# Fused attention and two expert layers: attention scores as fp32 products on half of the array's rows per head, and w3 times w_out formed behind the attention loop

**Trace summary.** How to read it: one execution, slowest core, us unless ns; L and a number is a source line. 1 busy time by engine, 2 the same in 40 slices (tenths; PEclk the granted TensorE clock), 3 DMA queues, 4 the chain that set the end, 5 groups by cost and what they waited for, 6 DMA issues and landing times.

```text
span 857.9 us, 14455 instructions
## 1 busy us (share of the span) xinstructions
PE 803.1 (94%) x4264; PEld 648.0 (76%) x4265; DVE 370.7 (43%) x1000; ACT 253.1 (29%) x629; POOL 183.8 (21%) x196
## 2 busy tenths in 40 slices
PE   3899899899899789999999999899999999999996
PEld 3566566566565378888888887798989999899994
DVE  6677576677667255454545455212121121211110
ACT  4777576677642222000000020321211212121120
POOL 7010101001015806200000062522221222222121
PEclk9999899999999899999999999999999999999999
DMA  6533224225125763300000034301001010100000
GB/s 144 122 76 82 64 61 104 50 65 134 33 75 183 225 232 114 121 24 24 14 23 24 24 112 134 99 1 74 1 31 44 1 73 0 61 12 12 25 1 37
DMA packets 80591, 58.76 MB, mean 68 GB/s; under 512 B 64544, under 2 KB 66208, under 8 KB 80544
## 3 DMA queue, kind: packets, MB, share of 16 engines
q1 hardware_dynamic: 72288, 34.04, 14.9%
q10 hardware_dynamic: 5344, 14.68, 5.2%
q0 software_dynamic: 2912, 9.48, 3.0%
HBM read 42.68 MB, written 11.57 MB: 63 GB/s over the span
## 4 chain that ended last, share of the span: by engine, by line
PE 75%; issue 7%; DVE 7%; ACT 4%; POOL 3%; DMA 1%; DVEq 0%; ACTq 0%; SPq 0%; POOLq 0%
PE bank L1154 13%; PE bank L1156 13%; PE bank L1155 13%; PE bank L1472 8%; PE bank L1474 8%; PE bank L1473 8%; PE bank L1225 3%; POOL x_sorted L495 3%; PE bank L1187 2%; PE bank L1205 2%; PE bank L1383 2%; ACT prob L608 1%; ACT kT1hi L586 1%; DVE kT0lo L796 1%; DVE kT1lo L796 1%
## 5 line engine op out<-in xcount | busy, mean ns | idle before, releaser
L1472 PE MATMUL bank<-yT_hi,wall 128*128 128x384 f32 x384 | 128.4, 334 | 1.9 <-DVE yT_lo L1122 1.9
L1474 PE MATMUL bank<-yT_hi,wall 128*128 128x384 f32 x384 | 128.3, 334 | 0.0
L1473 PE MATMUL bank<-yT_lo,wall 128*128 128x384 f32 x384 | 128.3, 334 | 0.0
L1131 DVE TENSOR_TENSOR ab_sb<-a_sb,bank 128x384 f32<-128x384 f32 x48 | 26.6, 554 | 173.9 <-PE bank L1474 173.9
L500 POOL TENSOR_TENSOR wall<-stage,wall 128x2048 fp32r<-128x2048 f32 (+1 forms) x10 | 46.0, 4608 | 207.8 <-ACT wall L717 153.7
L608 ACT ACTIVATE prob<-neg_s,neg_max 128x256 f32<-128x256 f32 (+2 forms) x160 | 74.2, 466 | 40.7 <-DVE neg_max L867 40.3
L523 POOL TENSOR_TENSOR abT_lo<-ab_sb,abT_hi 128x384 fp32r<-128x384 f32 x48 | 48.7, 1015 | 142.6 <-ACT abT_hi L742 142.6
L738 ACT ACTIVATE a_sb<-bank 128x384 f32<-128x384 f32 x48 | 23.6, 492 | 174.1 <-PE bank L1474 174.1
L1472 PEld LDWEIGHTS bank<-yT_hi,wall 128*128 128x128 f32 x384 | 72.1, 188 | 2.3 <-issue 2.1
L1473 PEld LDWEIGHTS bank<-yT_lo,wall 128*128 128x128 f32 x384 | 72.1, 188 | 0.2
L1474 PEld LDWEIGHTS bank<-yT_hi,wall 128*128 128x128 f32 x384 | 72.1, 188 | 0.0
(11 more groups left out here) (222 smaller groups left out, 1458.6 us busy)
## 6 DMA issues: line engine op xcount, KB each, us to landing
stage<-in_moe_w ACTq DMA_DIRECT2D x12, 1024.0 KB, 5.9
x_cur<-x_sorted SPq DMA_DIRECT2D x28, 256.0 KB, 2.7
q_raw<-in_q SPq DMA_DIRECT2D x32, 144.0 KB, 3.3
k_raw<-in_k SPq DMA_DIRECT2D x32, 144.0 KB, 3.3
v_sb<-in_v SPq DMA_DIRECT2D x32, 128.0 KB, 2.3
y_cur<-y_sb SPq DMA_DIRECT2D x5, 768.0 KB, 3.6
late_w<-in_moe_w SPq DMA_DIRECT2D x5, 512.0 KB, 5.4
wout_sb<-in_moe_w_out SPq DMA_DIRECT2D x2, 1024.0 KB, 7.0
```

What stands on the lines that cost most here:

```text
L1131: dve.tensor_tensor(ab_sb[f % 2], a_sb[f % 2], bank[2 + f % 2][:, 0:BN], ALU.mult).then_inc(ab_ready, 1)
L1472: pe.matmul(dst, wall[:, at:at + P], yT_hi[:, kc, :], start=(kc == 0), stop=False)
L1473: pe.matmul(dst, wall[:, at:at + P], yT_lo[:, kc, :], start=False, stop=False)
L1474: ins = pe.matmul(dst, wall[:, at + LO:at + LO + P], yT_hi[:, kc, :], start=False, stop=(kc == KC - 1))
```

**Old kernel.**

| | us |
|---|---|
| median of 3 executions | 859.95 (859.31 to 860.08) |
| profiled execution, span | 857.9 |
| TensorE busy in the span | 803.1 (94%) |
| VectorE / ScalarE / GpSimd busy | 370.7 / 253.1 / 183.8 |
| TensorE busy from 100 to 140 us (attention loop) | 39.39 of 40 |
| VectorE, ScalarE busy from 100 to 140 us | 29.44, 27.75 |
| two starts of the output rows' product L1225 in the loop | 130.10, 144.01 |
| TensorE busy from 290 to 310 us (end of the routing) | 12.42 of 20, granted clock 0.83 |

**Reference program.**

```python
# q, k, v: (4, 8, 576, 64) fp32; window 128
scores = scale * np.matmul(q, k.transpose(0, 1, 3, 2))
scores = np.where((rel >= 0) & (rel < window), scores + bias[None], -1000000000.0)
attn = softmax(scores)                                     # 1e-9 added to the sum
x = np.matmul(attn, v).transpose(0, 2, 1, 3).reshape(2304, 512)

logits = x @ w_gate + modality_bias[modality_id]           # 8 experts
e_idx = np.argmax(logits, axis=1); gate_w = probs[arange, e_idx]
out[mask] = gate_w[mask, None] * (np.maximum(x[mask] @ w1[e], 0.0) @ w2[e])   # per expert

h = (out @ m_w1) * (out @ m_w2) @ w3                       # w3: 1024 x 1024
return (h @ w_out).astype(np.float32)                      # w_out: 1024 x 512
```

**Modification.** Scores: q and k are evacuated from PSUM once each, as fp32 (q on ScalarE, k on VectorE), and not split. Each head's score tile is one fp32 product, whose contraction of 64 takes half of the array's rows, into a bank of its own. The tail of P x V moves from bank 5 to the end of bank 7, and TensorE waits for the evacuation of k ahead of the last P x V step. All eight row blocks of w3 x w_out come behind the loop; the loop has none.

```diff
+        def score_bank(i, j, h):
+            return (bank[0], bank[1], bank[3], bank[5])[(i + j) % 2 * 2 + h]
+        o_tail = bank[7][:, 512 - TAIL:512]
...
-            def high_qT(p, j):
+            def evac_qT(p, j):
                 act.wait_ge(qT_psum, p + 1)
-                dst = qT[j][0].rearrange("c (p r) -> c r p", r=RPP)
+                dst = qT[j][:, 0:S].rearrange("c (p r) -> c r p", r=RPP)
                 for n in range(2):
                     ins = act.activation(dst[:, n * 3:n * 3 + 3, :], bank[6 + n][:, 0:288].rearrange("c (r p) -> c r p", r=3), ACT.Copy)
-                ins.then_inc(qT_hi_done, 1)
-
-            def high_kT(p, j, first_bank):
...
+                ins.then_inc(qT_ready, 1)
...
-                    if i == 2 and not is_last:
-                        high_kT(p + 1, 1 - j, 6)
...
-                    if i == 4 and quarter and quarter[1] == 3:
-                        w34_rows_out(quarter[0])
...
-            def low_qT(p, j):
...
-            def low_kT(p, j, first_bank):
-                dve.wait_ge(kT_hi_done, p + 1)
...
+            def evac_kT(p, j, first_bank):
+                dve.wait_ge(kT_psum, p + 1)
+                dst = kT[j].rearrange("c (p r) -> c r p", r=RPP)
                 for n in range(2):
...
+                    ins = dve.tensor_copy(dst[:, n * 3:n * 3 + 3, :], bank[first_bank + n][:, 0:288].rearrange("c (r p) -> c r p", r=3))
                 ins.then_inc(kT_ready, 1)
...
-                    if i == 1 and quarter:
-                        evac_w3T(p)
...
-                    if i == 1 and not is_last:
-                        low_qT(p + 1, 1 - j)
                     if i == 3 and not is_last:
-                        low_kT(p + 1, 1 - j, 6)
+                        evac_kT(p + 1, 1 - j, 6)
...
-                dst = bank[(i + j) % 2][0:rows, 0:2 * nk].rearrange("p (h c) -> p h c", h=2)
-                q_hi, q_lo = [part[:, i * P:i * P + rows] for part in qT[j]]
-                k_hi, k_lo = [part[:, :, k0:k0 + nk] for part in kT[j]]
-                three(dst, q_hi, q_lo, k_hi, k_lo, True, True).then_inc(s_psum, 1)
+                for h in range(2):
+                    heads = slice(h * D, (h + 1) * D)
+                    ins = pe.matmul(score_bank(i, j, h)[:, 0:nk], qT[j][heads, i * P:(i + 1) * P], kT[j][heads, k0:k0 + nk],
+                                    start=True, stop=True)
+                ins.then_inc(s_psum, 1)
...
-                    if i in (2, 3) and quarter:
-                        times_wout(p, quarter, i - 2)
-
-                    if i == 0 and quarter:
-                        pe.wait_ge(normed, p)
-                        past_wait(pe)
-                        transpose_w3(half, j)
...
                     elif not is_first:
+                        if i == 2 and not is_last:
+                            pe.wait_ge(kT_ready, p + 2)
+                        elif i == 2:
+                            pe.wait_ge(normed, p)
                         prob_v(p - 1, None, 1 - j, QT - 3 + i)
...
                     if i == 3 and not is_first:
-                        if is_last:
-                            pe.wait_ge(normed, p)
-                        else:
-                            pe.wait_ge(kT_ready, p + 2)
-                        rows_and_logits(p - 1, quarter[1] if quarter else (p - 1) % HP)
+                        rows_and_logits(p - 1, col)
...
-            late_transpose(3)
-            late_times_wout(2, range(FC))
-            late_transpose(4)
-            late_times_wout(3, range(FC))
+            for g in range(3, FC):
+                late_transpose(g)
+                late_times_wout(g - 1, range(FC))
...
-            late_times_wout(4, range(0, 6))
+            late_times_wout(FC - 1, range(0, 6))
             transpose_sx(0, 0, 0)
-            late_times_wout(4, range(6, FC))
+            late_times_wout(FC - 1, range(6, FC))
```

More of the change, by code:

```diff
@@ L46, in attention_moe_kernel @@
     BLOCKS = NT // BT
-    EARLY = PAIRS // 4 - 1
     LATE_BUFS = 4
-    QC = F // P // 4
     ROUNDS = STEPS + STEPS % 2
@@ L110, in attention_moe_kernel @@
     a2 = Region(R_STAGE)
-    qT = [[a2(f"qT{j}{part}", [P, S], F32R) for part in ("hi", "lo")] for j in range(2)]
-    kT = [[a(f"kT{j}{part}", [P, 2, S], F32R) for part in ("hi", "lo")] for j in range(2)]
+    qT = [a2(f"qT{j}", [P, QT * P]) for j in range(2)]
+    kT = [a(f"kT{j}", [P, S]) for j in range(2)]
     prob = [a(f"prob{j}", [P, 2 * P]) for j in range(UNITS)]
@@ L128, in attention_moe_kernel @@
     wout_sb = o("wout_sb", [P, FC, DM])
[L129 to L132, removed]
+    late_w3 = [o(f"late_w3{j}", [P, F]) for j in range(LATE_BUFS)]
     late_w3T = [o(f"late_w3T{j}", [P, FC, P]) for j in range(2)]
@@ L135, in attention_moe_kernel @@
     neg_s = [o(f"neg_s{j}", [P, 2 * P]) for j in range(5)]
-    after_bias = Region(o.at)
     bias = o("bias", [P, H * 2 * P])
-    late_w3 += [after_bias(f"late_w3{j}", [P, F]) for j in range(2, LATE_BUFS)]
-    assert after_bias.at <= o.at
     rel = o("rel", [P, 2 * P])
@@ L225, in attention_moe_kernel @@
         waits_passed = sem("waits_passed")
-        qT_psum, qT_hi_done, qT_ready, kT_zeroed, kT_psum, kT_hi_done, kT_ready = map(
-            sem, ("qT_psum", "qT_hi_done", "qT_ready", "kT_zeroed", "kT_psum", "kT_hi_done", "kT_ready"))
+        qT_psum, qT_ready, pads_set, kT_psum, kT_ready = map(
+            sem, ("qT_psum", "qT_ready", "pads_set", "kT_psum", "kT_ready"))
         s_psum, neg_ready, prob_ready, probT_psum, pv_done = map(
@@ L238, in attention_moe_kernel @@
             sem, ("slots_ready", "experts_ready", "tables_ready", "scattered", "meta_ld", "gates_ready", "y_cleared"))
[L240 to L243, removed]
+        wout_ld = sem("wout_ld")
         late_T_psum, late_T_ready, late_psum, late_ready = map(sem, ("late_T_psum", "late_T_ready", "late_psum", "late_ready"))
@@ L279, in all_pairs @@
                 for n in range(1, 5):
-                    one_pair(it * 4 + n, it * 2 + n // 2, n % 2, (it, n - 1), False, False)
+                    one_pair(it * 4 + n, it * 2 + n // 2, n % 2, (n - 1) % HP, False, False)
             for p in range(PAIRS - 3, PAIRS):
-                one_pair(p, p // 2, p % 2, None, False, p == PAIRS - 1)
+                one_pair(p, p // 2, p % 2, (p - 1) % HP, False, p == PAIRS - 1)
+        def score_bank(i, j, h):
+            return (bank[0], bank[1], bank[3], bank[5])[(i + j) % 2 * 2 + h]
+        o_tail = bank[7][:, 512 - TAIL:512]
         def late_T_bank(g, half):
@@ L288, in late_bank @@
         def late_bank(g):
-            return bank[7] if g == FC - EARLY - 1 else bank[2 + g % 2]
+            return bank[7] if g == FC - 1 else bank[2 + g % 2]
         block = ctx.enter_context(nc.Block())
@@ L309, in load_v @@
                                  vh[:, (QT - 1) * P:S, :].rearrange("o p d -> p (o d)")).then_inc(v_ld[j], 16)
-            def load_w3(blk, m):
-                sp.dma_start(w3_part[1 - m % 2], w3_rows[:, ds(blk, 1), m * QC * P:(m + 1) * QC * P].rearrange("p o g -> p (o g)")) \
-                  .then_inc(w3_ld[1 - m % 2], 16)
             def load_wout(j):
                 half = FC // 2
-                sp.dma_start(wout_sb[:, j * half:(j + 1) * half, :], wout_rows[:, j * half:(j + 1) * half, :]).then_inc(wout_ld[j], 16)
+                sp.dma_start(wout_sb[:, j * half:(j + 1) * half, :], wout_rows[:, j * half:(j + 1) * half, :]).then_inc(wout_ld, 16)
             load_qk(0, 0)
@@ L322, in _ @@
             load_qk(1, 1)
-            load_w3(0, 0)
-            load_wout(0)
             load_v(1, 1)
@@ L336, in load_late @@
             def load_late(g):
-                sp.dma_start(late_w3[g % LATE_BUFS], w3_rows[:, EARLY + g, :]).then_inc(late_ld[g % LATE_BUFS], 16)
+                sp.dma_start(late_w3[g % LATE_BUFS], w3_rows[:, g, :]).then_inc(late_ld[g % LATE_BUFS], 16)
             def next_qk(p, j):
@@ L350, in _ @@
             next_qk(2, 0)
-            load_wout(1)
             next_qk(3, 1)
@@ L356, in _ @@
                     next_v(p, n % 2)
-                    if n < 3:
-                        load_w3(it, n + 1)
-                    else:
-                        load_w3(it + 1, 0)
                     next_qk(p + 2, n % 2)
[L362 to L367, removed]
+            load_wout(0)
+            load_wout(1)
+            for g in range(LATE_BUFS):
+                load_late(g)
             next_v(PAIRS - 2, 0)
@@ L372, in store_late @@
                 sp.wait_ge(late_ready, g + 1)
[L373 to L378, removed]
+                sp.dma_start(w34_rows[:, g, :], late_out[g % 2]).then_inc(late_st[g % 2], 16)
+            for g in range(LATE_BUFS, FC):
                 sp.wait_ge(late_T_psum, g - LATE_BUFS + 1)
                 load_late(g)
-            for g in range(FC - EARLY - 2):
-                store_late(g)
+                store_late(g - LATE_BUFS)
             sp.wait_ge(scattered, 16 * CB)
@@ L394, in _ @@
             load_x(1, 1)
```

(80 more changed lines are left out.)

**Predicted.** No engine was taken as full: a chain through all of them, via k's transposes and evacuation, sets the 13.91 us pair. 859.95 + 16.2 (w3 behind the loop) - 4.5 (loop) - 2.5 (start) = 869 us, range 851 to 885.

**Effect.** Change in run time: +2.7%.

The changed kernel takes 883.55 us (median of 4, 880.49 to 884.75) against 859.86 before: a ratio of 1.0273, with a 95% interval of 1.025 to 1.0296. It is slower by 23.7 us where the prediction had 9. The profiled execution took 880.49 us and has a span of 878.4 us, 20.5 more than the span before; the other executions were 2 to 4 us longer than the profiled one, which the trace can't explain.

The account below looks back on a forecast made before the run.

Parts of the forecast that it names:

- the length of a pair: Attention loop: following the order of the pair with measured durations gives 13.6 us, against 13.91 before.
- the wait: Attention loop: TensorE waits for the whole k evacuation one step earlier, ahead of P·V, some 2.2 us idle.
- the two score products that overlap on row halves: Attention loop scores: if halves by rows overlap, a score tile costs about 0.6 instead of 0.9 us.
- The term for the loop: Attention loop: the shorter pair gives back only some 0.3 x 15 = 4.5 us.
- no engine is full in the loop: Attention loop: no single engine is full; a chain through all of them sets the 13.91 us pair.
- The start: Ahead of the attention loop: the shorter start gives back some 2.5 us.
- The move of w3 x w_out behind the loop: Behind the loop: three more w3 chunks, 23.2 us; 6.0 fill a wait, perhaps 1 comes back; net +16.2.
- the wait for k would be mostly hidden: Attention loop: TensorE's removed work shows, the period falls to about 12.3 us, the loop gives 24, kernel 850.
- the row halves would not overlap: Attention loop scores: each tile costs about 0.4 us more and the kernel ends near 884 us.

**Why the prediction was wrong in its size.**

**The main cause.** The change puts TensorE's wait for the copy of k in front of the last P x V step, TensorE stands 2.39 us in each pair, and the granted clock then falls from 2.4 to 1.2 GHz for about 6 us. That makes a pair 15.42 us against 13.91 before. With TensorE kept at work through the same wait, by five products whose results nobody reads, a pair took 13.60 us and the kernel 856.9 instead of 883.6 us. From the score tile to the end of the wait it was 3.1 us with and without them, and the transposes behind it took 0.66 us instead of 1.11. So the fall of the clock is worth 26.6 us by the medians, more than the whole loss of 23.7; in the two traces the 13 pairs take 176.8 instead of 200.4 us, 23.6 less.

**The step that failed** is the length of a pair: the forecast followed the order of the pair with measured durations and got 13.6 us. The order, the wait (2.2 us forecast, 2.39 measured) and the two score products that overlap on row halves (0.6 us forecast, 0.70 measured for both heads at 256 columns) were right, and 13.6 us is what the pair takes at full clock. But all durations came from rows at the granted clock of 1.00, while the forecast itself put a new idle stretch of over 2 us into every pair. The term for the loop, -4.5 us, was really +19.6 for 13 pairs; with the stretches at the loop's return that went with the change (below) and 0.4 us behind the 13 pairs the loop's share is +7.3.

The forecast also said that no engine is full in the loop. TensorE was, with 39.39 of 40 us busy; what held was that its load alone did not set the pair. With the w3 products taken out it was busy 11.7 of 13.68 us, and the pair was only 0.25 us shorter.

**What masked a part of it.** The profile before held two pairs that took 20.11 and 19.46 us instead of 13.91, because VectorE stood 4.85 and 6.00 us at the return of the loop; with some 1 us where the loop is left this cost 12.7 us, which went with the change. The prediction has no term for it. With 48 idle instructions added to VectorE's loop body of the changed kernel two such stretches came back (3.65 and 3.57 us on VectorE, pairs of 21.54 and 21.10 us against 15.4 to 15.9), and in the one execution the span grew from 878.4 to 894.0; some 11.8 of these 15.6 us are the two pairs. The Trainium skill, page "Runtime: NRT & Kernel Launch", section "Instruction fetch mechanics", says that a taken branch to code outside the two pages held makes the sequencer fetch it first; the stretches that came back with the longer body fit this, though no trace shows where the pages lie. That it is a fetch is not shown.

**The start** gave 7.2 us instead of 2.5: the first output rows come at 33.34 instead of 40.49 us. The copies ahead of the first scores are shorter (TensorE's first score tile starts at 10.74 instead of 14.28), and a stop of TensorE in the first pair shrank from 3.17 to 1.26 us. A part of it is luck of the execution. In the profiled one of the changed kernel the products reached their full rate at about 14.5 us; in that of the run with the five added products only at about 36 us, and its first output rows came at 39.46. How far this moves the other executions, and so the medians, has no trace.

**The move of w3 x w_out behind the loop** was forecast at +16.2 us and measured at +15.8 up to the experts' first product. That a pair gets little shorter by it was right too: with that part alone it takes 13.66 us at full clock against 13.91, because the w3 products filled time in which TensorE otherwise waits. What the prediction did not see is that this time is then really idle. With that part alone TensorE waited some 1.9 us in each pair for a copy of ScalarE, the clock fell in some pairs (15.29 and 14.82 us), the attention ended 1.6 us later than before, and the kernel took 881.8 us; with idle products of as many columns in w3's place all pairs but the two at the loop's return took 13.6 to 13.8 us and the kernel 877.6. So in the old loop the w3 products cost 0.25 us a pair and held the clock up. The Trainium skill, page "TensorE: Matmul & The Clock Gate", section "What's actually happening", says that the throttled state is the default and that activity releases it; both pairs of runs agree (883.6 to 856.9 us and 881.8 to 877.6 us by added work on TensorE).

**Behind the first expert product** nothing was forecast, and 4.5 us came: TensorE stands 3.56 us as it enters the last layer (0.6 us before), and the granted clock from 540 to 580 us is 0.91 instead of 1.00. The stretch is there, with 3.0 to 3.7 us, in every kernel here that has w3 x w_out wholly behind the loop, with old or new scores. Whether it is a fetch of instructions as well was not tried.

**The two ways out that were named.** One was that the wait for k would be mostly hidden and the kernel end at 850. It did not happen as the change stands. With VectorE's copy of k put one place earlier, the wait was 0.81 us, a pair took 12.01 us and the kernel 832.2 us. So the new scores, with the shorter copies of q and k that go with them, are a gain of about 50 us against the old scores with w3 equally behind (881.8). By the two traces some 22 of them are the pairs (12.00 against 13.66 us at full clock), 11 the start, 9 the stretches at the loop's return and 7 the pairs in which the clock had fallen. The change lost most of the gain by the place of one copy.

The other was that the row halves would not overlap, at 0.4 us a tile, and the kernel end near 884. The measured 883.6 is near this only by accident: both heads together take 0.70 us, while five full-array products of the same 256 columns took 2.43 us, so that two in a row would take about 0.97 (an estimate from these). Nor does the sum for 884 come out: 0.4 us in five tiles of 15 pairs is 30 us, not 15.

The new scores with the w3 products left in the loop were not run. Whether these would have filled the wait for k and kept the clock up is open.

**The sum of the misses.** The forecast had +9 us, measured were +23.7. The loop came out 11.8 us worse than its term, the part behind the first expert product 4.5 us worse, the start 4.7 us better and the w3 blocks 0.4 us better. The last 3 us, between 20.5 by the profiled spans and 23.7 by the medians, were not located.

**What to carry to other kernels.**

Before an idle stretch on TensorE is accepted in a loop, price what follows it at the lower granted clock as well: here 2.4 us of waiting cost 1.8 us more behind it, in each of 13 pairs. Work that lies in another engine's shadow is nearly free (0.25 us a pair here) and may be what keeps the clock up, so moving it away can cost twice. A wait that moves forward should take its producer along: here one copy moved on VectorE was worth 51 us, 883.6 against 832.2.

**What the runs showed of the hardware.**

- Behind an idle stretch of 2.39 us once per 15.4 us the granted clock fell to 0.50 in every pair; behind one of 1.9 us once per 13.7 us (old scores, w3 behind the loop) it fell in some pairs and not in others; behind one of 0.81 us once per 12.0 us it stayed at 1.00.
- At the start of the kernel the granted clock can read 1.00 while products run at the lower rate: in the run with the five added products they took 4.21 us at 32.13 us and 2.43 us later. In the profiled executions of the changed kernel and its variants full rate came between about 14.5 and 36 us. There the durations must be read, not the clock row.
- Added products that nobody reads made a kernel faster twice: 883.6 to 856.9 us and 881.8 to 877.6 us.
- 48 more semaphore increments in the loop body of an engine with idle time brought back two stretches at the loop's return, which made their pairs some 6 us longer each (one execution; 15.6 us of span in all).
- Two fp32 products of 64 contraction rows and 256 columns, on different halves of the array's rows and into different banks, take 0.70 us together, against 0.65 us for two on different column halves and 2.43 us for five on the full array.
